# Attention outputs turned in the banks of y, with ScalarE issuing the stores of the x rows

**Profile.** The page is one execution under the profiler, slowest core; times in us unless marked ns, Lnnn a source line. Parts: engine busy times, 40 slices in busy tenths (PEclk is TensorE's granted clock), DMA queues, the critical chain, the costliest instruction groups (busy, mean ns, idle before and its releaser), DMA issues.

```text
span 884.1 us, 26607 instructions
## 1 busy us (share of the span) xinstructions
PE 846.9 (96%) x10769; PEld 777.7 (88%) x10770; DVE 465.4 (53%) x775; ACT 379.3 (43%) x735; POOL 210.3 (24%) x212
## 2 busy tenths in 40 slices
PE   5779999998899999999999999999999999999997
PEld 4679999986799999999998899899899899899897
DVE  6669999998944424432443931631631631631620
ACT  4558888777434323422443811521521621521520
POOL 3123333310178444534453000001001001001001
PEclk9999999999799999999999999999999999999999
DMA  8257777782245445354546110010010010000000
GB/s 301 80 208 257 263 270 260 256 291 93 80 132 202 165 142 174 131 157 147 172 131 168 36 45 27 0 44 27 0 44 27 0 44 27 0 9 27 1 10 27
DMA packets 44097, 98.94 MB, mean 112 GB/s; under 512 B 11232, under 2 KB 30944, under 8 KB 40096
## 3 DMA queue, kind: packets, MB, share of 16 engines
q1 hardware_dynamic: 39056, 85.98, 28.1%
q0 software_dynamic: 3776, 11.36, 4.2%
q10 hardware_dynamic: 1232, 1.15, 0.4%
HBM read 83.70 MB, written 14.79 MB: 111 GB/s over the span
## 4 chain that ended last, share of the span: by engine, by line
PE 77%; DVE 5%; DMA 3%; issue 3%; SPq 1%; ACT 1%; DVEq 0%; POOL 0%; ACTq 0%; POOLq 0%
PE h_banks L1487 23%; PE y_banks L1497 23%; PE h_banks L1449 13%; PE y_banks L1468 13%; DMA x_rows<-xs 3%; PE yt L405 1%; PE xt_ps L1423 1%; DVE A L717 1%; SPq L189 1%; PE ms L367 1%; DVE RK L670 1%; PE ms L439 1%; DVE R L670 0%; PE ms L379 0%; ACT St L566 0%
## 5 line engine op out<-in xcount | busy, mean ns | idle before, releaser
L1487 PE MATMUL h_banks<-yT,W 128*128 128x512 f32 x864 | 202.6, 395 | 0.0
L1497 PE MATMUL y_banks<-W,g 128*128 128x384 f32 x1152 | 200.8, 334 | 0.0
L1497 PEld LDWEIGHTS y_banks<-W,g 128*128 128x128 f32 x1152 | 200.0, 188 | 0.6
L1487 PEld LDWEIGHTS h_banks<-yT,W 128*128 128x128 f32 x864 | 161.8, 187 | 39.2 <-issue 0.2
L1566 ACT ACTIVATE relu<-h_banks 128x512 f32<-128x512 f32 x96 | 57.7, 601 | 237.2 <-PE h_banks L1487 237.2
L1449 PE MATMUL h_banks<-xT,W 128*128 128x432 f32 x576 | 115.7, 362 | 1.1 <-ACT xT L1517 1.1
L1468 PE MATMUL y_banks<-h,W 128*128 128x432 f32 x576 | 116.5, 359 | 0.0
L1449 PEld LDWEIGHTS h_banks<-xT,W 128*128 128x128 f32 x576 | 109.7, 191 | 5.8 <-issue 1.2
L1468 PEld LDWEIGHTS y_banks<-h,W 128*128 128x128 f32 x576 | 106.8, 188 | 4.5
L1393 POOL DMA_INDIRECT out<-stage,ids_now x24 | 23.4, 977 | 354.1 <-DVE stage L1661 354.1
L1643 DVE TENSOR_TENSOR relu<-relu 128x512 f32<-128x512 f32 x96 | 66.4, 692 | 70.8 <-ACT g L1570 70.1
(11 more groups left out here) (174 smaller groups left out, 978.2 us busy)
## 6 DMA issues: line engine op xcount, KB each, us to landing
stage<-in_w SPq DMA_DIRECT2D x15, 1536.0 KB, 7.0
V<-in_vs SPq DMA_DIRECT2D x16, 1296.0 KB, 8.0
RK<-in_rkw SPq DMA_DIRECT2D x15, 1160.0 KB, 5.2
y_columns<-y_sb SPq DMA_DIRECT2D x8, 648.0 KB, 3.8
x_rows<-xs SPq DMA_DIRECT2D x32, 144.0 KB, 6.9
yb<-y_columns SPq DMA_DIRECT2D x5, 768.0 KB, 4.3
stage<-in_w_in SPq DMA_DIRECT2D x2, 1536.0 KB, 6.4
stage<-in_w_out SPq DMA_DIRECT2D x2, 1536.0 KB, 6.9
```

The costliest lines, as they stand in the source:

```text
L1487: ins = pe.matmul(h_ps[f % BANKS][:], w_in_of[wp][:, f // NF1, k, f % NF1 * P:(f % NF1 + 1) * P], yT[yp][:, k, :], start=(k == 0 and i == ...
L1497: ins = pe.matmul(y_ps[s % 2][:, 0:X], g[gp][:, f, s * P:(s + 1) * P], w_out_of[wp][:, f, :], start=(f == 0 and i == 0), stop=(f == NF2 - ...
```

**Starting point.**

| what | before |
|---|---|
| time, median of 3 runs | 883.35 us (883.31 to 884.91) |
| the profiled execution's own time | 885.93 us |
| its span in the profile | 884.1 us |
| VectorE (DVE) busy in it | 465.4 us (53%) |
| ScalarE (ACT) busy in it | 379.3 us (43%) |
| TensorE (PE) busy in it | 846.9 us (96%) |
| last copy of the attention's outputs ends at | 212.06 us |
| first expert product starts at | 239.09 us |

**Task.**

```python
def _attn_ref(r, k, v, w, u):
    B, H, S, D = r.shape
    state = np.zeros((B, H, D, D), dtype=np.float32)
    y = np.zeros_like(r)
    for t in range(S):
        kt, vt, rt, wt = (k[:, :, t], v[:, :, t], r[:, :, t], w[:, :, t])
        cur = np.einsum('bhd,bhe->bhde', u[None] * kt, vt)
        y[:, :, t] = np.einsum('bhd,bhde->bhe', rt, state + cur)
        state = wt[:, :, :, None] * state + np.einsum('bhd,bhe->bhde', kt, vt)
    return y

def _moe_ref(x, w_gate, w_output_gate, w1, w2):
    logits = x @ w_gate
    e_idx = np.argmax(logits, axis=1)
    probs = np.exp(logits - logits.max(-1, keepdims=True))
    probs /= probs.sum(-1, keepdims=True) + 1e-09
    gate_w = probs[np.arange(N), e_idx]
    eom = 1.0 / (1.0 + np.exp(-(x @ w_output_gate)))
    for e in range(E):
        mask = e_idx == e
        out[mask] = gate_w[mask, None] * eom[mask, e, None] * (np.maximum(x[mask] @ w1[e], 0.0) @ w2[e])
    return out

x = attn_out.transpose(0, 2, 1, 3).reshape(B * S, H * D)
r = np.maximum(_moe_ref(x, ...) @ w_in, 0.0)
return (r * r) @ w_out
```

**Patch.** Three things change in the attention and one in the routing. TensorE turns y into rows in the banks `yt` in place of `ms`, and the wait for the rows' copy moves from `turn_k` to the first product of `within`. ScalarE, in place of SyncE, issues the four stores of x rows, right behind its copies of every second pair; SyncE's two loads of expert weights at the end of the attention move behind its last loads of v. In ScalarE's list `copy_yt` moves ahead of `move_k(y, 5)`, and in VectorE's list `scale_r(x, 0)` moves to the second place. In the routing, the first tile of the expert is added into `place` before the masking, so that one reduction over the experts and one addition fall away.

```diff
@@ -180,14 +180,6 @@
             sp.wait_ge(xt_full[z.s], z.twos + 1 + LEAD)
             sp.sem_inc(carrier, 1)
 
-        def store_x(z, n):
-            sp.wait_ge(xs_ready[z.s], z.twos + 1 + LEAD)
-            sp.sem_inc(carrier, 1)
-            rows = x_dram[bass.ds(n // 2 * S, S), bass.ds(n % 2 * (4 * D), 4 * D)].rearrange("(c z y p) x -> y z p c x", z=2, y=2, p=32)
-            for y in range(2):
-                for z in range(2):
-                    sp.dma_start(rows[y, z], xs[(2 * y + z) * 32:(2 * y + z + 1) * 32]).then_inc(stored, 16)
-
         sp.sem_inc(stored, STORED_AHEAD)
         load_rk(pair(0, 0))
         load_rk(pair(0, 1))
@@ -202,21 +194,19 @@
                 load_rk(pair(n, o + 2))
                 v_free(pair(n, o - 2))
                 load_v(pair(n, o))
-            store_x(pair(n, 1), n)
 
         last = N_PAIRS // 2 - 2
         for o in range(2, 4):
             rk_free(pair(last, o))
             sp.sem_inc(rk_loaded[o % 2], 16)
-            load_half(sp, stage, o - 2, (w1, w2)[o - 2][0], staged)
             v_free(pair(last, o - 2))
             load_v(pair(last, o))
-        store_x(pair(last, 1), last)
+        for half in range(2):
+            load_half(sp, stage, half, (w1, w2)[half][0], staged)
         rk_free(pair(last, 4))
         sp.sem_inc(rk_loaded[0], 16)
         v_free(pair(last, 2))
         sp.sem_inc(v_loaded[0], 32)
-        store_x(pair(last, 3), last + 1)
 
     def decay(p, l):
         return RK[p.s][:, W_AT:W_AT + S] if l == 0 else T[p.s][:, T_AT[l]:T_AT[l + 1]]
@@ -360,8 +350,6 @@
                 return
             pe.wait_ge(level_done[p.s][5], p.twos + 1)
             pe.wait_ge(k_moved[p.s][5], p.twos + 1)
-            if before is not None:
-                pe.wait_ge(xs_ready[before.s], before.twos + 1 + LEAD)
             for i in range(GROUPS):
                 at = i // 3 * 512 + i % 3 * P
                 ins = pe.transpose(ms[:, at:at + P], K[5][:, i * P:(i + 1) * P], fixed[:, 0:P])
@@ -380,10 +368,13 @@
                                         V[p.s][half(q), (i * 2 + h) * D:(i * 2 + h + 1) * D], start=True, stop=True)
             ins.then_inc(kv_full[p.s], 1)
 
-        def within(p, l):
-
-            if p is None:
-                return
+        def within(p, l, before=None):
+
+            if p is None:
+                return
+            if before is not None:
+                pe.wait_ge(xs_ready[before.s], before.twos + 1 + LEAD)
+                pe.sem_inc(carrier, 1)
             s = block_of(l)
             for c in range(CP):
                 for odd in range(2 if l == 1 else 1):
@@ -436,7 +427,7 @@
             for i in range(GROUPS):
                 odd = i % 2
                 at = odd * 512 + i // 2 * TURN
-                ins = pe.matmul(ms[:, at:at + TURN], yT[:, odd, i // 2 * P:(i // 2 + 1) * P], turn[p.s][:, odd * GATED:odd * GATED + TURN],
+                ins = pe.matmul(yt[:, at:at + TURN], yT[:, odd, i // 2 * P:(i // 2 + 1) * P], turn[p.s][:, odd * GATED:odd * GATED + TURN],
                                 start=True, stop=True)
             ins.then_inc(xt_full[p.s], 1)
 
@@ -445,7 +436,7 @@
             scores(x, 0, z)
             scores(y, 3)
             turn_k(z, zz)
-            within(z, 0)
+            within(z, 0, zz)
             within(z, 1)
             chunk_states(z)
             scores(y, 4)
@@ -593,13 +584,21 @@
 
             def turned(even, odd, cols):
 
-                return bass.AP(ms, even, [[2 * 512, P], [512 + odd - even, 2], [TURN, CP], [1, cols]])
+                return bass.AP(yt, even, [[2 * 512, P], [512 + odd - even, 2], [TURN, CP], [1, cols]])
 
             for h in range(2):
                 cols = slice((p.s * 2 + h) * D, (p.s * 2 + h + 1) * D)
                 nc.scalar.copy(out[:, :, :, cols], turned(GATED + D * h, D * (1 - h), D))
             nc.scalar.copy(lgp[:, bass.ds(p.index * GROUPS, GROUPS), :].rearrange("p (i a) e -> p a i e", a=2),
                            turned(0, 2 * D, GATED)).then_inc(xs_ready[p.s], 1)
+
+        def store_x(z, n):
+            act.wait_ge(xs_ready[z.s], z.twos + 1 + LEAD)
+            act.sem_inc(carrier, 1)
+            rows = x_dram[bass.ds(n // 2 * S, S), bass.ds(n % 2 * (4 * D), 4 * D)].rearrange("(c z y p) x -> y z p c x", z=2, y=2, p=32)
+            for y in range(2):
+                for z in range(2):
+                    act.dma_start(rows[y, z], xs[(2 * y + z) * 32:(2 * y + z + 1) * 32]).then_inc(stored, 16)
 
         def body(n, o):
             x1, x, y, z, zz = (pair(n, o - d) for d in range(-1, 4))
@@ -611,12 +610,14 @@
             move_k(y, 4)
             copy_scores(y, 4)
             scale_r(x1)
+            copy_yt(z, zz)
             move_k(y, 5)
-            copy_yt(z, zz)
             move_r(x, z)
             copy_scores(y, 5)
             move_k(x, 2)
             copy_x(z, y)
+            if o == 3:
+                store_x(z, n)
 
 
         act.wait_ge(cleared, 1)
@@ -729,10 +730,10 @@
         def body(n, o):
             x, y, z = (pair(n, o - d) for d in range(3))
             scale_k(y, 3)
+            scale_r(x, 0)
             scale_k(x, 0)
             scale_r(y, 3)
             mask_scores(y, 3)
-            scale_r(x, 0)
             scale_k(x, 1)
             scale_k(y, 4)
             mask_scores(x, 0, z)
...
@@ -977,16 +978,15 @@
         vec.scalar_tensor_tensor(out=place[:], in0=upto[:], scalar=-(SLOTS - 1) / 2, in1=cnt_ps[:, 0:TILES * E].rearrange("p (e t) -> p e t", e=E),
                                  op0=ALU.add, op1=ALU.add)
         link(vec.tensor_tensor(tiles_before[:], tiles_upto[:], n_tiles[:], ALU.subtract))
-        vec.tensor_tensor(bases[:], over(tiles_before[:], [P, E, TILES]), one_hot, ALU.mult)
+        link(vec.scalar_tensor_tensor(out=place[:], in0=over(tiles_before[:], [P, E, TILES]), scalar=float(SLOTS), in1=place[:],
+                                      op0=ALU.mult, op1=ALU.add))
         link(vec.tensor_tensor(place[:], place[:], one_hot, ALU.mult))
-        vec.tensor_reduce(col["base"][:], by_group(bases[:]), AX.X, ALU.add)
         link(vec.tensor_reduce(col["pos"][:], by_group(place[:]), AX.X, ALU.add))
 
         pos, tile, part, row = (col[c][:] for c in ("pos", "tile", "part", "row"))
         link(vec.tensor_scalar(tile, pos, 1.0 / SLOTS, MAGIC, ALU.mult, ALU.add))
         link(vec.tensor_scalar(tile, tile, -MAGIC, ((SLOTS - 1) / 2 - (P - 1) / 2) / (SUB * P - SLOTS), ALU.add, ALU.add))
         link(vec.scalar_tensor_tensor(out=pos, in0=tile, scalar=float(SUB * P - SLOTS), in1=pos, op0=ALU.mult, op1=ALU.add))
-        link(vec.scalar_tensor_tensor(out=pos, in0=col["base"][:], scalar=float(SUB * P), in1=pos, op0=ALU.mult, op1=ALU.add))
         link(vec.tensor_scalar(part, pos, 1.0 / P, MAGIC, ALU.mult, ALU.add))
         link(vec.tensor_scalar(part, part, -MAGIC, None, ALU.add))
         vec.tensor_tensor(in_part[:, :, 0:SUB], over(part, [P, TILES, SUB]), each(parts[:, 0:SUB], [P, TILES, SUB]), ALU.is_equal)
```

More of the change, by code:

```diff
@@ L884, in routing @@
     lg = sb("lg", [P, TILES, 2 * E])
-    names = ("mx", "first", "zs", "ssum", "en", "scale", "pos", "tile", "base", "part", "row")
+    names = ("mx", "first", "zs", "ssum", "en", "scale", "pos", "tile", "part", "row")
     col = {n: sb("c_" + n, [P, TILES]) for n in names}
@@ L888, in routing @@
     hot = sb("hot", [P, E, TILES], F32R)
-    upto, place, bases = (sb(n, [P, E, TILES]) for n in ("upto", "place", "bases"))
+    upto, place = (sb(n, [P, E, TILES]) for n in ("upto", "place"))
     used, fits = sb("used", [P, E, MAX_PER_EXPERT]), sb("fits", [P, E, MAX_PER_EXPERT])
@@ L901, in routing @@
     found, empty = sb("found", [P, PARTS]), sb("empty", [P, PARTS])
-    cnt_ps, tot_ps, first_ps, _, tab_ps, idle_ps = (ctx.enter_context(nc.psum_tensor(n, [P, 512], F32))
-                                                 for n in ("cnt_ps", "tot_ps", "first_ps", "unused_ps", "tab_ps", "idle_ps"))
+    cnt_ps, tot_ps, first_ps, _, tab_ps, _, idle_ps = (ctx.enter_context(nc.psum_tensor(n, [P, 512], F32))
+                                                 for n in ("cnt_ps", "tot_ps", "first_ps", "unused_ps", "tab_ps", "unused_ps2", "idle_ps"))
     step = sem("route_step")
```

**After the run.** New time over old: 1.0188, so slower.

The changed kernel takes 902.49 us (898.02 to 906.18, 6 runs) against 884.38 us (883.31 to 887.2, 6 runs) of the kernel before, measured beside it: a ratio of 1.0188 with a 95% interval of 1.0162 to 1.0213. It is slower by about 18 us, above the range that was forecast.

A forecast was written before the change was run, and what follows sets the result against it. The prediction took VectorE to bound the attention. Its terms gave 12 - 4 - 0.8 = about +7 us, taken as +5 us for issue time hidden in ScalarE's idle time: 888 us, 878.5 to 893 in 8 cases of 10.

The forecast's parts named there:

- VectorE bounds the attention, and a wait put into its list isn't won back: Attention: VectorE busy 38.52 us of 40, ScalarE 31.95; only VectorE's present waits can be gained, and new ones are lost.
- The issue on ScalarE delays the copy of `K_rows`, the state products and the scan, once per loop pass: Attention loop: four stores take ScalarE about 2 us, some 0.3 us spare; scan 1.7 us late, seven times, 12 us.
- Part of the issue may hide in ScalarE's own idle time: ScalarE in the attention: idle time may absorb part of issuing the stores, so about +7 us was taken as +5 us.
- The gains: Attention: free banks and an earlier store end late copies of rows, about 4 us; routing loses two operations, about 0.8 us.
- The strongest way to the other side: ScalarE issues four stores in well under 1 us, delaying nothing; about 878.5 us; faster by over 0.2% had chance 0.32.

**Why the prediction was wrong in size.**

The main cause of the 18 us: ScalarE, which feeds VectorE in every half step, computes nothing for 3.1 us (2.92 to 3.25) behind every second pair to issue four stores, and VectorE, the engine that bounds the attention, waits for it: in the half step that was read closely, 0.99 us at the scaling of K and 1.37 us at the scan of the states. With nothing but the four stores given back to SyncE the kernel took 881.98 us in place of 902.49 us; with nothing but the four stores moved to ScalarE the kernel before took 901.68 us.

- **VectorE bounds the attention, and a wait put into its list isn't won back: right.** In a stretch of 40 us (100 to 140) it was busy 38.52 us before and 34.70 us after, and its two waits for ScalarE came to 17.0 us in the changed attention; its last scan came 17.1 us later.
- **The issue on ScalarE delays the copy of `K_rows`, the state products and the scan, once per loop pass: right in kind, too small in size.** This is the step that failed: the forecast let the issues stand in ScalarE's list for "about 2 us", took off 0.3 us to spare, and so had the scan "late by about 1.7 us", 12 us for seven stores. The issues did take 1.94 to 2.27 us, as SyncE's 2.21 us had suggested. But the hole in ScalarE's list was 3.1 us on average, because about 1 us more passes around them (0.47 us before the first and 0.50 us after the last in the half step that was read closely); the forecast had this at nothing. With its own 0.3 us to spare, 3.1 gives 2.8 us per store, and 2.8 us is what was measured: against the kernel with the stores on SyncE, 16.59 us for six. So the term is about 20 us and not 12; in the times it was 20.5 us (902.49 less 881.98).
- **One wait was missing from the argument, but it is not what made the term too small.** The first thing behind the stores in ScalarE's list is a move of K, which VectorE's scaling of K needs; the forecast followed only the path by `K_rows` to the scan. With half of the issues on ScalarE (a hole of 2.0 us) VectorE waited 0.8 us for this move in all, with all of them 8.0 us. By the kernel's lists the copy of the states that the scan needs doesn't depend on this scaling, so without the wait at K VectorE would have stood as much longer at the scan; no run separates the two.
- **"Part of the issue may hide in ScalarE's own idle time": wrong.** The 2 us taken off for this were not there. ScalarE's idle time lies before its copy of the states (1.02 us in the half step that was read closely), where it waits for products that the late copy of `K_rows` has held up: it comes behind the delay and moves with it.
- **The gains, forecast as 4.8 us: about right.** With the stores on SyncE the rest of the change made the kernel faster by 0.42% (0.14 to 0.71%), about 3.7 us of 886.29. In the traces, the attention from the third scan of states to the last went from 141.77 to 137.71 us, 4.1 us less where the forecast had 4 us, most of it in the last half step (13.64 to 10.36 us from scan to scan); the routing, from its first operation to the first table of row numbers, went from 15.94 to 14.77 us. The profiled execution gave 3.0 us of this back before the third scan, at a granted clock of TensorE of 0.85 from 20 to 60 us against 0.96. The changed kernel has the gain in the last half step (10.36 us) and in the routing too, hidden under the loss.
- **The strongest way to the other side, a cheap issue, did not come about.** Its price was fair: with no issue on ScalarE the kernel took 881.98 us, 4.3 us under the median of the kernel before in the same set of runs, where the forecast had 4.8 us.

With the corrected term, 20 less 4.8 is +15 us over 884.38, so near 899 us, within the measured runs (898.02 to 906.18). The gains, smaller by about 1 us than forecast, make up a part of what lies between that and the median of 902.49 us; the rest was not taken apart. TensorE's granted clock (a share of full speed, the mean of a stretch) does not make the 18 us. In the changed kernel it was 0.87 from 20 to 60 us and 0.88 from 60 to 100 us, against 0.96 and 1.00 before. With nothing but the stores moved to ScalarE it was 0.91 and 0.96 there, and 1.00 from 100 to 220 us, and the kernel still took 901.68 us; with the stores on SyncE it was 0.85 from 20 to 60 us, at 881.3 us of span.

On what an issue is worth, the Trainium skill says two things that bear on this. The Trainium skill's page "DMA: Bandwidth & Descriptors", section "Issuing engines are not separate DMA queues", says that issuing from several engines saves only the sequencer's time to start a transfer, usually small beside the transfer. This trace agrees on the ratio (1.94 us for four issues, a median of 7.9 us to landing), and here the small part is what counted. The Trainium skill's page "Perfetto Trace Analysis", section "Per-instruction lifecycle: what the profiler-reported window actually captures", says that the slice of such an issue covers the sequencer's work with the descriptor generator and not the movement of the data. The trace agrees: the four issues in the half step that was read closely are slices of 0.34 to 0.42 us, and their transfers landed 7.7 to 8.0 us after the issue.

**What to carry to other kernels.**

In these runs the issue of a DMA took time in the list of the engine that issued it, and the busy columns didn't count it: ScalarE's busy time stayed at 379 us while it lost about 3 us per loop pass. Price an issue as the whole hole in the list, from the last operation before the issues to the first behind them, take off only the slack that a trace shows on the way to the bounding engine (0.3 us here), and multiply by the number of times. ScalarE, 80% busy in the attention and feeding VectorE with 0.3 us to spare, was no place for four issues; with the same issues on SyncE, which computes nothing, the kernel took 881.98 us in place of 902.49 us.

**What the runs showed of the hardware that was not expected.**

- Around the four issues ScalarE lost almost 1 us more than the issues' own span: in one half step 0.47 us from its last copy to the first issue and 0.50 us from the last issue to the next copy, and over seven stores a mean hole of 3.11 us for issues of 2.12 us. With two issues (1.04 us) the mean hole was still 2.03 us, so again 0.99 us beside them.
- Filling the same place in ScalarE's list with 3.01 us of copies that nobody reads brought the kernel to 901.32 us, against 902.49 us with the four issues there and 881.98 us with neither.
